# First search phase of an expert router: 20 of 24 tiles chosen and compared within the last attention chunk

## The diff under test

In phase one no expert is closed and no token taken, so the sums and products with `closed` and `nd` are left out of it. The choice of the best expert, the key bits and the first digit are made in two parts: for 20 tiles after the masks of step 22, and for the 4 tiles of the last chunk when all logits are there. The comparisons of the 20 tiles stand in step 23 as four instructions of 5 tiles, those of the 4 tiles are a fifth. TensorE counts in the order of these parts. The buffers that this needs lie at the start of the arena, over attention buffers that are no longer in use by then.

```diff
         off[0] = 0
+        marks = at(NT * P // 2)
+        eq, val, oh = (at(NT * E) for _ in range(3))
+        co = at(NT * E, BF16)
+        in_digit = at(2 * NT, BF16)
+        top, low = (at(NT) for _ in range(2))
+        bm, ob, bits7 = (at(NT, I32) for _ in range(3))
         w1_sb = [at(KT * FF) for _ in range(2)]
...
         def parts_of(r):
-            return 1 if handing_out(r // DIGITS, r % DIGITS) else 3
+            return B + 1 if r == 0 else 1 if handing_out(r // DIGITS, r % DIGITS) else 3
...
+        LAST = range(NC - 1, NT, NC)
...
+            def count_first():
+
+                early = [n for n in range(NT) if n not in LAST]
+                for i, n in enumerate(early + list(LAST)):
+                    if i % (NC - 1) == 0:
+                        pe.wait_ge(ev("compared"), i // (NC - 1) + 1)
+                    mm = pe.matmul(search_bank[:, counts_at:counts_at + E], cmp_[:, n * P:(n + 1) * P],
+                                   co[:, n * E:(n + 1) * E], start=(i == 0), stop=(i == NT - 1))
+                mm.then_inc(ev("counted"), 1)
...
-                    count(ph * DIGITS + d)
+                    if ph == 0 and d == 0:
+                        count_first()
+                    else:
+                        count(ph * DIGITS + d)
...
+            def choose_first(cs_):
+
+                w = cs_.stop - cs_.start
+                shape = [P, B, w, E]
...
+                if cs_.start > 0:
+                    dve.wait_ge(ev("logits_taken"), NT)
+                else:
+                    dve.wait_ge(ev("logits_taken"), NT - B)
+                dve.wait_ge(ev("tables"), 1)
+                link(dve.tensor_reduce(narrow(top), wide(lg), axis=AX.X, op=ALU.max))
+                link(dve.tensor_tensor(wide(eq), wide(lg), spread_e(top), ALU.is_equal))
+                link(dve.scalar_tensor_tensor(wide(val), wide(eq), -99.0, wide(iota_e[:, :]), ALU.mult, ALU.add))
+                link(dve.tensor_reduce(narrow(low), wide(val), axis=AX.X, op=ALU.min))
+                link(dve.tensor_tensor(wide(oh), wide(val), spread_e(low), ALU.is_equal))
+                link(dve.tensor_copy(wide(co), wide(oh)))
+                tb = top.bitcast(I32)
+                link(dve.tensor_scalar(narrow(bm), narrow(tb), 31, -2 ** 31, ALU.arith_shift_right, ALU.bitwise_or))
+                link(dve.tensor_tensor(narrow(ob), narrow(tb), narrow(bm), ALU.bitwise_xor))
+                link(dve.tensor_scalar(narrow(bits7), narrow(ob), 25, None, ALU.logical_shift_right))
+                link(dve.tensor_scalar(in_digit.rearrange("p (b c k) -> p b c k", b=B, k=2)[:, :, cs_, :],
+                                       narrow(bits7).unsqueeze(3).broadcast_to([P, B, w, 2]), 1.0, None, ALU.add))
+
+            def compare_first(tiles):
+
+                w = len(range(*tiles.indices(NT)))
+                shape = [P, w, P // 2, 2]
+                dve.tensor_tensor(
+                    cmp_.rearrange("p (n t c) -> p n t c", t=P // 2, c=2)[:, tiles, :, :],
+                    in_digit.rearrange("p (n c) -> p n c", c=2)[:, tiles, :].unsqueeze(2).broadcast_to(shape),
+                    thresholds[:, :].rearrange("p (t c) -> p t c", c=2).unsqueeze(1).broadcast_to(shape),
+                    ALU.is_gt).then_inc(ev("compared"), 1)
...
                 if s < STEPS - B:
                     fill(third)
+                if s == STEPS - 2:
+                    choose_first(slice(0, NC - 1))
+                if s == STEPS - 1:
+                    for b in range(B):
+                        compare_first(slice(b * NC, b * NC + NC - 1))
                 if s >= 2:
                     take_logits(s - 2)
             for s in range(STEPS - 2, STEPS):
                 take_logits(s)
-
-            link = Chain(dve, ev("dve_chain"))
+            choose_first(slice(NC - 1, NC))
+            compare_first(slice(NC - 1, NT, NC))
...
             for ph in range(PHASES):
                 if ph == 1:
                     place_step(ph - 1, 6)
-                link(dve.tensor_tensor(te_(lm), te_(lg), over_n(closed), ALU.add))
-                best(te_(lm))
-                if ph >= 2:
-                    place_step(ph - 1, 6)
-                link(dve.tensor_tensor(te_(co), te_(oh), over_e(nd), ALU.mult))
-
-                tb = top.bitcast(I32)
-                link(dve.tensor_scalar(bm, tb, 31, -2 ** 31, ALU.arith_shift_right, ALU.bitwise_or))
-                link(dve.tensor_tensor(ob, tb, bm, ALU.bitwise_xor))
-                link(dve.tensor_scalar(bits7, ob, 25, None, ALU.logical_shift_right))
-                link(dve.scalar_tensor_tensor(pairs_of, twice(bits7), 1.0, twice(nd), ALU.add, ALU.mult))
                 r = ph * DIGITS
-                compare(r)
+                if ph >= 1:
+                    link(dve.tensor_tensor(te_(lm), te_(lg), over_n(closed), ALU.add))
+                    best(te_(lm))
...
+                    compare(r)
                 link(dve.tensor_scalar(bits14, ob, 18, None, ALU.logical_shift_right))
```

More of the change, by code:

```diff
@@ L153, in build @@
         res = [at(DM) for _ in range(2)]
-        lm, eq, val, oh, selm, fo, tot, inc, rk = (at(NT * E) for _ in range(9))
-        co, fob = (at(NT * E, BF16) for _ in range(2))
+        lm, selm, fo, tot, inc, rk = (at(NT * E) for _ in range(6))
+        fob = at(NT * E, BF16)
         counted = at(2 * E, BF16)
@@ L164, in build @@
         slot_lo, slot_hi = at(NT, I32), at(NT, I32)
-        marks = at(NT * P // 2)
         in_lane = marks.bitcast(BF16)
@@ L172, in build @@
         slot_xe = [at(RW) for _ in range(2)]
-        top, low, nd, key14, key20, low6, low12, rest, ka, ga, gb, drop, pos, act_, se = (at(NT) for _ in range(15))
-        bm, ob, bits7, bits14, bits20, bits12, bits6 = (at(NT, I32) for _ in range(7))
+        nd, key14, key20, low6, low12, rest, ka, ga, gb, drop, pos, act_, se = (at(NT) for _ in range(13))
+        bits14, bits20, bits12, bits6 = (at(NT, I32) for _ in range(4))
         expert_no = at(E, I32)
         cmp_ = in_lane
-        in_digit = at(2 * NT, BF16)
         hp, fm = at(1), at(1)
@@ L1323, in update, with wide, narrow, spread_e @@
                     dve.tensor_tensor(heads(state[b], D), heads(xs, D), spread(c, b, D), ALU.mult).then_inc(ev("state_ready"), 1)
+            link = Chain(dve, ev("dve_chain"))
+            def choose_first(cs_):
+                w = cs_.stop - cs_.start
+                shape = [P, B, w, E]
+                def wide(t):
+                    return t[:, 0:NT * E].rearrange("p (b c e) -> p b c e", b=B, e=E)[:, :, cs_, :]
+                def narrow(t):
+                    return t.rearrange("p (b c) -> p b c", b=B)[:, :, cs_]
+                def spread_e(t):
+                    return narrow(t).unsqueeze(3).broadcast_to(shape)
+                if cs_.start > 0:
[15 more added lines that the diff above has]
+                                       narrow(bits7).unsqueeze(3).broadcast_to([P, B, w, 2]), 1.0, None, ALU.add))
@@ L1504, in _ @@
                     place_step(ph - 1, 6)
-                link(dve.tensor_tensor(te_(lm), te_(lg), over_n(closed), ALU.add))
-                best(te_(lm))
-                if ph >= 2:
-                    place_step(ph - 1, 6)
-                link(dve.tensor_tensor(te_(co), te_(oh), over_e(nd), ALU.mult))
-                tb = top.bitcast(I32)
-                link(dve.tensor_scalar(bm, tb, 31, -2 ** 31, ALU.arith_shift_right, ALU.bitwise_or))
-                link(dve.tensor_tensor(ob, tb, bm, ALU.bitwise_xor))
-                link(dve.tensor_scalar(bits7, ob, 25, None, ALU.logical_shift_right))
-                link(dve.scalar_tensor_tensor(pairs_of, twice(bits7), 1.0, twice(nd), ALU.add, ALU.mult))
-                r = ph * DIGITS
-                compare(r)
+                r = ph * DIGITS
+                if ph >= 1:
+                    link(dve.tensor_tensor(te_(lm), te_(lg), over_n(closed), ALU.add))
+                    best(te_(lm))
+                    if ph >= 2:
+                        place_step(ph - 1, 6)
+                    link(dve.tensor_tensor(te_(co), te_(oh), over_e(nd), ALU.mult))
+                    tb = top.bitcast(I32)
+                    link(dve.tensor_scalar(bm, tb, 31, -2 ** 31, ALU.arith_shift_right, ALU.bitwise_or))
+                    link(dve.tensor_tensor(ob, tb, bm, ALU.bitwise_xor))
+                    link(dve.tensor_scalar(bits7, ob, 25, None, ALU.logical_shift_right))
+                    link(dve.scalar_tensor_tensor(pairs_of, twice(bits7), 1.0, twice(nd), ALU.add, ALU.mult))
+                    compare(r)
                 link(dve.tensor_scalar(bits14, ob, 18, None, ALU.logical_shift_right))
```

## The program it belongs to

```python
def _moe_ref(x, w_gate, w1, w2):
    N, D = x.shape                 # 3072, 384
    E = w_gate.shape[1]            # 8
    cap = N // E                   # 384
    logits = x @ w_gate
    flat = logits.flatten()
    order = np.argsort(-flat)
    assigned = -np.ones(N, dtype=np.int64)
    counts = np.zeros(E, dtype=np.int64)
    for idx in order:
        tok, e = (int(idx) // E, int(idx) % E)
        if assigned[tok] >= 0 or counts[e] >= cap:
            continue
        assigned[tok] = e
        counts[e] += 1
        if (assigned >= 0).all():
            break
    out = np.zeros((N, D), dtype=np.float32)
    for e in range(E):
        mask = assigned == e
        h = np.maximum(x[mask] @ w1[e], 0.0)
        out[mask] = h @ w2[e]
    return out.astype(np.float32)
```

## Baseline

| what | value |
|---|---|
| time, median of 3 runs | 824.29 us (818.78 to 825.12) |
| the profiled execution's own time | 821.38 us |
| its span in the trace | 819.6 us |
| TensorE busy (matmul) | 702.8 us, 86% |
| VectorE busy | 460.6 us, 56% |
| TensorE's share of the chain that ended last | 63% |
| VectorE's share of that chain | 20% |
| last logits of the attention summed | 262.42 us from the span's start |
| VectorE busy, 260 to 270 us | 6.89 of 10.00 us |
| TensorE busy, 260 to 270 us | 2.43 of 10.00 us |
| granted TensorE clock, 240 to 260 / 260 to 270 / 270 to 310 us | 0.95 / 0.63 / 0.50 |

### Profiler output for the unedited kernel

How to read it: one execution, slowest core, us unless ns; L and a number is a source line. 1 busy time by engine, 2 the same in 40 slices (tenths; PEclk the granted TensorE clock), 3 DMA queues, 4 the chain that set the end, 5 groups by cost and what they waited for, 6 DMA issues and landing times.

```text
span 819.6 us, 13962 instructions
## 1 busy us (share of the span) xinstructions
PE 702.8 (86%) x4958; PEld 531.1 (65%) x4958; DVE 460.6 (56%) x1202; ACT 313.4 (38%) x583; POOL 215.9 (26%) x278
## 2 busy tenths in 40 slices
PE   0078889888886329999999999999999999999997
PEld 0067779777886215666666666666667787778885
DVE  6979899999973784666666666733234200000000
ACT  7879898989712001121212121212222222222221
POOL 1264565756170010111111111112722210000000
PEclk9999898999999557999999999999999999999999
DMA  9294869576572050505142433344437999998991
GB/s 328 54 276 115 252 175 289 136 239 159 164 183 60 1 184 1 183 30 183 38 176 68 146 102 111 129 161 138 153 111 248 348 391 329 326 324 293 323 320 37
DMA packets 93096, 149.17 MB, mean 182 GB/s; under 512 B 21781, under 2 KB 70577, under 8 KB 92272
## 3 DMA queue, kind: packets, MB, share of 16 engines
q1 hardware_dynamic: 65584, 116.12, 42.5%
q0 software_dynamic: 11328, 23.80, 9.9%
q10 hardware_dynamic: 16128, 8.52, 3.7%
HBM read 112.58 MB, written 19.93 MB: 162 GB/s over the span
## 4 chain that ended last, share of the span: by engine, by line
PE 63%; DVE 20%; issue 5%; DMA 5%; SPq 3%; ACT 2%; POOL 1%; DVEq 0%; ACTq 0%; POOLq 0%
PE bank L1003 16%; PE bank L1016 16%; PE bank L1121 9%; PE bank L1130 9%; SPq L298 3%; DVE arena L1206 3%; PE bank L954 3%; PE bank L884 3%; DMA arena<-sorted 2%; DVE arena L1238 2%; DVE arena L1222 2%; PE bank L1040 2%; DMA arena<-arena 2%; DVE arena L1290 2%; DVE arena L1276 1%
## 5 line engine op out<-in xcount | busy, mean ns | idle before, releaser
L1003 PE MATMUL bank<-arena 128*128 128x384 f32 x384 | 139.4, 507 | 0.7 <-ACT arena L724 0.7
L1016 PE MATMUL bank<-arena 128*128 128x384 f32 x384 | 137.2, 493 | 0.0
L884 PE MATMUL bank<-arena 96*128 96x224 f32 (+1 forms) x384 | 84.5, 381 | 15.8 <-ACT arena L635 6.3
L1121 PEld LDWEIGHTS bank<-arena 128*128 128x128 f32 x816 | 94.1, 192 | 5.2 <-ACT arena L791 0.7
L1003 PEld LDWEIGHTS bank<-arena 128*128 128x128 f32 x384 | 70.2, 194 | 42.0 <-issue 5.7
L1121 PE MATMUL bank<-arena 128*128 128x128 f32 x816 | 94.7, 275 | 0.6 <-ACT arena L791 0.6
L1704 DVE SCALAR_TENSOR_TENSOR arena<-bank,arena 128x384 f32<-128x384 f32 x17 | 10.5, 618 | 150.2 <-PE bank L1130 150.2
L1130 PE MATMUL bank<-arena 128*128 128x384 f32 x272 | 93.4, 486 | 0.0
L429 POOL DMA_DIRECT2D arena<-arena x129 | 71.4, 568 | 79.5 <-DVE arena L1238 76.9
L1016 PEld LDWEIGHTS bank<-arena 128*128 128x128 f32 x384 | 68.0, 190 | 34.2
L884 PEld LDWEIGHTS bank<-arena 96*128 96x128 f32 x384 | 75.9, 216 | 19.6 <-issue 13.7
(11 more groups left out here) (276 smaller groups left out, 1082.3 us busy)
## 6 DMA issues: line engine op xcount, KB each, us to landing
arena<-in_moe_w SPq DMA_DIRECT2D x50, 1536.0 KB, 8.0
arena<-arena POOLq DMA_DIRECT2D x47, 144.0 KB, 3.3
arena<-arena SPq DMA_DIRECT2D x46, 144.0 KB, 3.5
arena<-in_v SPq DMA_DIRECT2D x6, 1024.0 KB, 9.5
arena<-in_a_re SPq DMA_DIRECT2D x12, 384.0 KB, 4.1
arena<-in_a_im SPq DMA_DIRECT2D x12, 384.0 KB, 4.5
arena<-in_q SPq DMA_DIRECT2D x12, 384.0 KB, 5.8
arena<-in_k SPq DMA_DIRECT2D x12, 384.0 KB, 6.6
```

The source lines that it names most:

```text
L884: mm = pe.matmul(bank[i][:, to:to + width], keys[p][0:SD, j * KW + e * P:j * KW + (e + 1) * P], queries[p][0:SD, from_:from_ + width], sta ...
L1003: mm = pe.matmul(pP[f % 2][:, 0:CAP], w1_sb[p][:, kt * FF + f * P:kt * FF + (f + 1) * P], xeT[p][:, kt * CAP:(kt + 1) * CAP], start=(kt == ...
L1016: mm = pe.matmul((pY, pKV)[m % 2][:, 0:DM], hT[p][:, f * CAP + t * P:f * CAP + (t + 1) * P], w2_sb[p][:, f * DM:(f + 1) * DM], start=(f == ...
L1121: mm = pe.matmul(slot_hidden[f % 4][:, 0:P], w1_sb[p][:, kt * FF + f * P:kt * FF + (f + 1) * P], xeT[p][:, kt * P:(kt + 1) * P], start=(kt ...
```

## Measured

About level: a run takes 0.41% less time than it did.

The changed kernel took 818.33 us (median of 20 runs, 815.58 to 822.01), the kernel before on the same chips 821.08 us (median of 20 runs, 817.75 to 828.84). The ratio is 0.9959 with a 95% interval of 0.9942 to 0.9976: 3.4 us less, with 2.0 to 4.8 us as bounds, clear of zero and well under 1%.

What follows compares the result with a forecast made beforehand. VectorE alone was taken to bound the stretch from last logits to first flag: 2.1, 0.36, 0.5 and 0.9 us sum to 3.9 instead of 6.84 us. That 3.0 us gain, set against earlier runs' spread, gave 820.8 us, range 816.0 to 824.2.

Steps and rivals of the forecast that it cites:

- The sum behind the last logits: VectorE from last logits to first flag: operations, comparison, clears and key operations sum to 3.9 us instead of 6.84 us.
- ten small operations: Choice for the last 4 tiles on VectorE, behind the last logits: at most 32 columns, 0.22 us each or less, 2.1 us.
- the fifth comparison: Comparison of the last 4 tiles behind the last logits: a sixth of 1.90 us, about 0.36 us with its fixed part.
- the clears: Three clears on VectorE between the last comparison and the first flag: 0.5 us.
- the key operations: Four VectorE operations before the first flag: 0.9 us, covering the last counts on TensorE.
- What moved forward is free: End of attention: 2.9 us of choice and 1.6 us of comparisons fall into VectorE pauses of 2.83 us; its end stays.
- the way that the prediction feared: Strided choice takes twice its time; masks, logits, last rows of x slip over 3 us; 826 us; no separate chance given.
- One to one into the end: Behind the first flag: everything should come 3.0 us earlier, through to the end.
- that TensorE then works through to the end: Behind the first flag: reason given for everything there coming 3.0 us earlier.
- that all up to the first closed expert hangs on the flag: Behind the first flag: what follows, up to the first closed expert and its weights, waits for that flag.
- The early counts: TensorE's last counts before the first flag: covered by VectorE's four key operations, 0.9 us.
- The time itself: Whole kernel: 820.8 us, range 816.0 to 824.2 us, a gain of 0.4%; within 1% given 0.95.

## Review

### Why the prediction was right

**The main cause.** The kernel became 3.4 us faster (ratio 0.9959, 0.9942 to 0.9976) because VectorE's work between the last logits and the first flag of the search shrank from 6.84 to 3.91 us, 2.93 us, and everything behind starts from that flag. The 2.93 us, read from one trace of each, lie inside the 2.0 to 4.8 us of the times. With choice and comparisons of all 24 tiles put back behind the last logits, and all else of the change kept, that stretch took 6.49 us and the kernel 1.0004 (0.9981 to 1.0027) of the time before. So 2.58 of the 2.93 us come from the placement, 1.49 us for the comparisons and 1.09 us for the choice (with the comparisons alone put back it was 5.40 us). The 0.35 us left are the leaner first phase, without the sum with `closed` and with simpler products, 0.50 us, less 0.17 us for comparing in five instructions instead of three.

**The sum behind the last logits.** The prediction put 2.1 us for ten small operations, 0.36 us for the fifth comparison, 0.5 us for the clears and 0.9 us for the key operations, 3.9 us in all. Measured were 2.16 us (261.96 to 264.12), 0.38, 0.48 and 0.86 us, and 3.91 us in all. It held because every term was taken from instructions of like size, or larger ones scaled down, in the same trace. The choice keeps all ten operations with a sixth of the columns, and yet it takes 2.16 us instead of 3.12 us (263.95 to 267.07 with all 24 tiles behind the logits): an operation of 192 columns took 0.36 us, one of 32 columns 0.19 us. Scaling 3.12 us by the number of tiles would have given 0.5 us, and a gain 1.6 us too large.

The Trainium skill, page "VectorE: DVE Perf Modes", section on the errata, gives (N + 151) / 0.96 ns for a sum of two fp32 tensors of N elements per lane, and calls this exact at N of 512 and 2048. Estimates by it for 192, 160 and 32 columns are 0.357, 0.324 and 0.191 us; the traces agree, with 0.36, 0.33 and 0.19 us.

**What moved forward is free.** The prediction said that 2.9 us of choice and 1.6 us of comparisons fall into two pauses of 2.83 us, and that the attention's end stays. It does: from the second mask of step 22 to the last logits it is 13.08 us in both kernels, with 4.1 us more of VectorE work in between. How much room there is was shown by making the choice of the 20 tiles twice there: the last logits came 0.43 us later relative to that mask, and TensorE waited 0.36 us for masks. Some 2.5 us of room were thus left beside one choice.

The same trace answers the way that the prediction feared: the strided choice takes twice its time, masks, logits and last rows slip by over 3 us, and the kernel takes 826 us. The choice did not take twice its time: an operation on the 160 columns of 20 tiles, with gaps between the batches, took 0.33 us, a dense one of 192 columns 0.36 us. And had it done so, the slip would have been far smaller: with the choice made twice, 5.8 us in all, the masks ended 2.57 us later, but the last logits came only 0.43 us later, since in the changed kernel 2.18 us lie between the end of the masks and their use. Nor does a slip of 3 us against a gain of 3.0 us add up to 826 us. This way did not come, and by these rows its working was wrong too.

**One to one into the end.** The prediction took the 3.0 us at the flag as 3.0 us at the end. With 10.80 us of small operations added behind the last logits, the median rose by 10.8 us. By the ratios it is 10.3 us. Over seven kernels (before, changed, and the changed one with one edit each), whose flags lay between 265.84 and 278.11 us, the first write of the second mixture's rows came 304.9 to 305.8 us behind the flag. With the 10.80 us added it was 305.61 us, without them 305.74 us. So nothing up to this write makes up for a shift. TensorE's granted clock is 0.50 from the flag to 310 us in both kernels, and the first loads of an expert's weights are issued 19.1 us behind the flag in both (288.35 and 284.92 us).

The reason that the prediction gave, that TensorE then works through to the end, does not fit the first stretch behind the flag: in the 44.2 us up to 310 us TensorE is busy for 16.2 us and VectorE for 32.7 us. There it is the search on VectorE that keeps the distance, and the prediction's other sentence, that all up to the first closed expert hangs on the flag, is the one that fits.

**The early counts.** The prediction said that the key operations cover the last counts on TensorE. More is true: with all 24 counts held back until the last comparison, the flag came at the same 3.91 us. Their early start has no part in the gain. Their order was not tried alone; the counts, even held back, ended 0.43 us before the flag.

**The time itself.** The prediction's 820.8 us stood 2.5 us above the measured 818.33 us, inside its range of 816.0 to 824.2 us. Its difference was right, 3.0 us against 3.4 us (2.0 to 4.8) measured and 2.93 us in the timeline. Off was the level: it was set between a median of three runs, 824.29 us, and one profiled run at 821.38 us. With 20 runs the kernel before has 821.08 us; less 3.0 us, this is 818.1 us. The range holds the 821.08 us of the kernel before as well, so a time inside it does not tell a gain from none; the 2.93 us of the timeline do.

### What to carry to other kernels

When a reduction over all tiles follows a pipelined stage, do the per-tile part for the tiles that are there while the stage drains. Measure the room by the pause of the engine and by the moment at which another engine needs its next result, not by its busy share: here the pause of 2.83 us and the 2.18 us up to the masks' use together held the choice and some 2.5 us more. Count what remains behind the last input by the number of instructions first and by their width second: leaving a sixth of the columns in ten operations left two thirds of their time.

### What the runs showed of the hardware that was not expected

Comparisons without a wait between them overlap: one of 640 bf16 columns is recorded with 0.48 us, but four of them took 1.69 us from the first start to the last end, so 0.40 us from start to start; the clears likewise began 0.38 us behind the start of a comparison of 0.43 us. A term of a sum should be taken from start to start.

Of the spread between executions the traces show two places, and both lie outside the change. The last logits of the seven kernels, with the same attention, came between 261.48 and 264.37 us, of which only 0.43 us were made by an edit. From the first write of the second mixture's rows to the end of the span it took 242.7 us in one kernel (comparisons alone late) and 247.3 us in another (counts late), although nothing there was changed. In that last part TensorE waited 0.2 us for rows of tokens in the first and 4.2 us in the second. Beside such swings a gain of 2.9 us is read from the stretch in the timeline, and the end only confirms it over many runs.
